# First expert's low parts moved to VectorE between the last logit sums, and other small moves

## The edit

There are three parts. First, the units of the first expert rotate through three banks (`unit_bank`); ScalarE writes ReLU straight into the high part, and VectorE takes the low part from the bank (`hidden_low`) in a loop that makes two logit sums after each unit. `choose` comes after the low part of unit 12, `ranks` after that of unit 14; `rank_sums` goes behind unit 14 on TensorE. GpSimd has no work in these units. Second, `keep_busy` multiplies the identity with itself, after GpSimd's constants are set, and 5 times at the start in place of 8. Third, the low part of the third piece (`W2`) goes ahead of that of the last x (`X3`) on VectorE.

```diff
-        FIRST_DVE = order("... X2 C3 X3 W2")
+        FIRST_DVE = order("... X2 C3 W2 X3")
-        AT_START = 8
+        AT_START = 5
+        CHOSEN = TC * E // 2
+        def unit_bank(t, k):
+            return (h1_ps + (acc_ps[2],))[(0, 1, 0)[k] if k < 3 else (2, 1, 0)[k % 3]] if is_first(t) else h1_ps[k % 2]
 # gpsimd
-            for k in range(UNITS):
-                pool.wait_ge(h1_hi_set, k + 1)
-                low_part = pool.tensor_tensor(... ALU.subtract)
-                low_part.then_inc(h1_lo_set, 1)
 # scalar, first_hidden(k)
-                if k >= 2:
-                    act.wait_ge(h1_lo_set, k - 1)
-                act.activation(h_act[:, k % 2, 0:HALF], h1_ps[k % 2][:, 0:HALF], ACT.Relu).then_inc(h1_kept, 1)
-                act.activation(hid_hi[...], h_act[:, k % 2, 0:HALF], ACT.Copy).then_inc(h1_hi_set, 1)
+                act.activation(hid_hi[...], unit_bank(FIRST, k)[:, 0:HALF], ACT.Relu).then_inc(h1_hi_set, 1)
 # scalar, loop over units
-            logits_exp(LAST)
+                if k == CHOSEN + 1:
+                    logits_exp(LAST)
 # vector
-            for x in range(TC * E):
-                if x % 2 and x // 2 < TURNS - KC:
-                    rows_low(FIRST, KC + x // 2)
-                logit_sum(LAST, x)
-            choose(LAST)
-            ranks(LAST)
+            for k in range(UNITS):
+                hidden_low(FIRST, k)
+                if 1 <= k <= TURNS - KC:
+                    rows_low(FIRST, KC + k - 1)
+                for x in range(2 * k, min(2 * k + 2, TC * E)):
+                    logit_sum(LAST, x)
+                if k == CHOSEN:
+                    choose(LAST)
+                if k == CHOSEN + 2:
+                    ranks(LAST)
 # tensor, unit(t, k)
-                elif k >= 2:
-                    pe.wait_ge(h1_kept, k - 1)
+                elif k >= 3:
+                    pe.wait_ge(h1_lo_set, k - 2)
+                    if k == 3:
+                        pe.wait_ge(row_copied, TC * TILES)
+                elif k == 2:
+                    pe.wait_ge(h1_lo_set, 1)
 # tensor, keep_busy and start
-                    pe.matmul(gate_ps[:, 0:P], zeros[:, :], zeros[:, :], start=True, stop=True)
-            pe.wait_ge(consts_set, 1)
+                    pe.matmul(gate_ps[:, 0:P], ident[:, :], ident[:, :], start=True, stop=True)
+            pe.wait_ge(consts_set, POOL_CONSTS)
             keep_busy(AT_START)
 # tensor, loop over units
+                if k == CHOSEN + 2:
+                    rank_sums(LAST)
-            result(0, 0, lambda f: rank_sums(LAST) if f == 3 else None)
+            result(0, 0)
```

More of the change, by code:

```diff
@@ L263, in linear_attention_moe_moe @@
         xd_turned, xd_hi_set, xd_lo_set = sem("xd_turned"), sem("xd_hi_set"), sem("xd_lo_set")
-        h1_summed, h1_kept, h1_hi_set, h1_lo_set = (sem(x) for x in ("h1_summed", "h1_kept", "h1_hi_set", "h1_lo_set"))
+        h1_summed, h1_hi_set, h1_lo_set = (sem(x) for x in ("h1_summed", "h1_hi_set", "h1_lo_set"))
         y_summed, y_parted = sem("y_summed"), sem("y_parted")
@@ L275, in order @@
             return [(word[0],) + tuple(int(n) for n in word[1:].split(".")) for word in text.split()]
-        FIRST_DVE = order("H0 M0 H1 A0 M1 A1 B0 M2 Q0 B1 H2 C0 Q1 A2 B2 H3 C1 M3 Q2 A3 X0 W0 C2 B3 X1 Q3 X2 C3 X3 W2")
+        FIRST_DVE = order("H0 M0 H1 A0 M1 A1 B0 M2 Q0 B1 H2 C0 Q1 A2 B2 H3 C1 M3 Q2 A3 X0 W0 C2 B3 X1 Q3 X2 C3 W2 X3")
         FIRST_ACT = order("E0 K0 E1 E2 K1 W0 C0 D0 W1 K2 X0 C1 D1 W2 E3 X1 C2 D2 K3 W3 X2 D3 C3 W4 X3 S0")
@@ L682, in _ @@
                 tile(u)
-            for k in range(UNITS):
-                s, f = k // FC2, k % FC2
-                pool.wait_ge(h1_hi_set, k + 1)
[L687 to L692, removed]
-                low_part.then_inc(h1_lo_set, 1)
             for g in range(TC):
@@ L862, in first_hidden @@
                 act.wait_ge(h1_summed, k + 1)
-                if k >= 2:
-                    act.wait_ge(h1_lo_set, k - 1)
-                else:
-                    act.wait_ge(out_summed, TC * (FC * TILES - 1))
-                act.activation(h_act[:, k % 2, 0:HALF], h1_ps[k % 2][:, 0:HALF], ACT.Relu).then_inc(h1_kept, 1)
                 act.wait_ge(out_summed, TC * FC * TILES)
-                act.wait_ge(h1_kept, k + 1)
-                act.activation(hid_hi[:, f, HALF * s:HALF * (s + 1)], h_act[:, k % 2, 0:HALF], ACT.Copy).then_inc(h1_hi_set, 1)
+                act.activation(hid_hi[:, f, HALF * s:HALF * (s + 1)], unit_bank(FIRST, k)[:, 0:HALF], ACT.Relu).then_inc(h1_hi_set, 1)
             def hidden(t):
@@ L1146, in rows_low, with hidden_low @@
                                   ALU.subtract).then_inc(xd_lo_set, 1)
+            def hidden_low(t, k):
+                s, f = k // FC2, k % FC2
+                ps = unit_bank(t, k)
+                dve.wait_ge(h1_hi_set, UNITS * t + k + 1)
+                main = min(HALF * (s + 1), MAIN) - HALF * s
+                low_part = dve.scalar_tensor_tensor(out=hid_lo[:, f, HALF * s:HALF * s + main], in0=ps[:, 0:main], scalar=0.0,
+                                                    in1=hid_hi[:, f, HALF * s:HALF * s + main].bitcast(F32), op0=ALU.max,
+                                                    op1=ALU.subtract)
+                if main < HALF:
+                    low_part = dve.scalar_tensor_tensor(out=hid_lo_rest[:, f, :], in0=ps[:, main:HALF], scalar=0.0,
+                                                        in1=hid_hi[:, f, MAIN:SLOTS].bitcast(F32), op0=ALU.max,
+                                                        op1=ALU.subtract)
+                low_part.then_inc(h1_lo_set, 1)
             def hidden(t):
                 for k in range(UNITS):
[L1150 to L1160, removed]
+                    hidden_low(t, k)
                     if k < KC:
@@ L1451, in unit @@
                 slots = slice(HALF * s, HALF * (s + 1))
-                product(h1_ps[k % 2][:, 0:HALF], [(w1_cols(w1_hi, c, f), w1_cols(w1_lo, c, f), xd_hi[:, c, slots], xd_lo[:, c, slots])
+                product(unit_bank(t, k)[:, 0:HALF], [(w1_cols(w1_hi, c, f), w1_cols(w1_lo, c, f), xd_hi[:, c, slots], xd_lo[:, c, slots])
                                                   for c in range(KC)], ready).then_inc(h1_summed, 1)
@@ L1492, in keep_busy @@
                 for _ in range(n):
-                    pe.matmul(gate_ps[:, 0:P], zeros[:, :], zeros[:, :], start=True, stop=True)
-            pe.wait_ge(consts_set, 1)
+                    pe.matmul(gate_ps[:, 0:P], ident[:, :], ident[:, :], start=True, stop=True)
+            pe.wait_ge(consts_set, POOL_CONSTS)
             keep_busy(AT_START)
-            pe.wait_ge(consts_set, POOL_CONSTS)
             pe.wait_ge(dve_consts, DVE_CONSTS)
```

## The program it belongs to

```python
q_s = exp(q - max(q, -1)); q_s /= sum(q_s, -1) + 1e-9
k_s = exp(k - max(k, 2));  k_s /= sum(k_s, 2) + 1e-9
x = q_s @ (k_s^T @ v)                       # 2304 rows of 512
x = (sigmoid(x @ w_gate) * (x @ w_val)) @ w_out
logits = x @ w_route                        # 8 experts
e = argmax(logits); gate = softmax(logits)[e]
# each token takes the next place of its expert, up to 576 places
h = relu(disp[e] @ w1[e]); y = h @ w2[e]
out[token] = gate * y[e, place]
```

## Where the time went without the edit

| what | before |
|---|---|
| median of 3 runs | 745.84 us (744.94 to 746.13) |
| profiled execution: its time, its span | 744.49 us, 742.5 us |
| PE busy, of the span | 729.1 us (98%) |
| DVE busy | 369.2 us (50%) |
| ACT busy | 287.5 us (39%) |
| POOL busy | 263.5 us (35%) |
| DVE, POOL busy from 524 to 544 us | 20.0 us, 15.4 us |
| longest wait of PE for data | 2.2 us, for the gathered rows of the second expert |

### Profiler output for the unedited kernel

How to read it: one execution, slowest core, us unless ns; L and a number is a source line. 1 busy time by engine, 2 the same in 40 slices (tenths; PEclk the granted TensorE clock), 3 DMA queues, 4 the chain that set the end, 5 groups by cost and what they waited for, 6 DMA issues and landing times.

```text
span 742.5 us, 11697 instructions
## 1 busy us (share of the span) xinstructions
PE 729.1 (98%) x4378; PEld 660.3 (89%) x4378; DVE 369.2 (50%) x863; ACT 287.5 (39%) x489; POOL 263.5 (35%) x240
## 2 busy tenths in 40 slices
PE   8999999999999999999999999999998999999996
PEld 6898999999899989999999989998987988988984
DVE  7656424542566546674355338623873533433521
ACT  4757552112334354344311231433633433423432
POOL 3578631222324334242222122351565431511212
PEclk9999999999999999999999999999999999999999
DMA  9981059940111121110100011331106451442231
GB/s 251 324 271 33 17 115 36 255 115 1 44 49 49 49 55 54 53 43 17 43 1 1 1 43 58 114 97 27 43 1 208 158 181 56 140 159 89 74 127 49
DMA packets 51014, 64.96 MB, mean 87 GB/s; under 512 B 12692, under 2 KB 39320, under 8 KB 50840
## 3 DMA queue, kind: packets, MB, share of 16 engines
q1 hardware_dynamic: 46808, 54.87, 28.3%
q0 software_dynamic: 4160, 9.48, 4.1%
HBM read 49.33 MB, written 15.00 MB: 87 GB/s over the span
## 4 chain that ended last, share of the span: by engine, by line
PE 90%; DMA 2%; DVE 2%; POOL 2%; issue 1%; ACT 1%; SPq 1%; DVEq 0%; POOLq 0%; ACTq 0%
PE val_ps L1250 9%; PE val_ps L1252 9%; PE val_ps L1251 9%; PE gate_ps L1250 8%; PE gate_ps L1252 8%; PE gate_ps L1251 8%; PE acc_ps L1357 7%; PE acc_ps L1359 7%; PE acc_ps L1358 7%; PE acc_ps L1477 3%; PE acc_ps L1476 3%; PE acc_ps L1475 3%; PE attn_ps L1286 1%; PE rank_ps L1315 1%; PE misc_ps L1315 1%
## 5 line engine op out<-in xcount | busy, mean ns | idle before, releaser
L663 POOL TENSOR_TENSOR h_lo<-h_act,h_hi 128x384 fp32r<-128x384 f32 x72 | 86.8, 1206 | 259.1 <-ACT h_hi L841 259.1
L841 ACT ACTIVATE h_hi<-h_act 128x384 fp32r<-128x384 f32 x72 | 37.8, 525 | 224.8 <-DVE h_act L1129 224.7
L1129 DVE TENSOR_TENSOR h_act<-val_ps,h_act 128x384 f32<-128x384 f32 x71 | 39.5, 557 | 166.6 <-PE val_ps L1252 166.5
L1062 DVE SCALAR_TENSOR_TENSOR product_buf<-row_buf,wr_all 128x512 bf16<-128x512 f32 x144 | 115.8, 843 | 4.0 <-ACT row_buf L813 3.8
L1250 PE MATMUL val_ps<-x_hi,wv_hi 128*128 128x384 f32 x280 | 96.0, 343 | 0.0
L1252 PE MATMUL val_ps<-x_hi,wv_lo 128*128 128x384 f32 x280 | 94.1, 336 | 0.0
L1250 PE MATMUL gate_ps<-x_hi,wg_hi 128*128 128x384 f32 x276 | 93.9, 340 | 0.0
L1251 PE MATMUL val_ps<-x_lo,wv_hi 128*128 128x384 f32 x280 | 93.9, 335 | 0.0
L1252 PE MATMUL gate_ps<-x_hi,wg_lo 128*128 128x384 f32 x276 | 92.6, 335 | 0.0
L1251 PE MATMUL gate_ps<-x_lo,wg_hi 128*128 128x384 f32 x276 | 92.4, 335 | 0.0
L1357 PE MATMUL acc_ps<-wo_hi,h_hi 128*128 128x512 f32 x216 | 88.8, 411 | 0.0
(11 more groups left out here) (256 smaller groups left out, 1522.8 us busy)
## 6 DMA issues: line engine op xcount, KB each, us to landing
w_raw<-in_moe_w SPq DMA_DIRECT2D x36, 512.0 KB, 5.2
moe_rows<-row_buf SPq DMA_DIRECT2D x18, 256.0 KB, 2.4
out_rows<-zeros SPq DMA_DIRECT2D x1, 4608.0 KB, 24.4
v_buf<-in_v SPq DMA_DIRECT2D x28, 144.0 KB, 3.5
k_buf<-in_k SPq DMA_DIRECT2D x13, 288.0 KB, 3.4
wg_raw<-in_moe_w_gate SPq DMA_DIRECT2D x6, 512.0 KB, 10.8
wv_raw<-in_moe_w_val SPq DMA_DIRECT2D x6, 512.0 KB, 11.9
wo_raw<-in_moe_w_out SPq DMA_DIRECT2D x6, 512.0 KB, 11.7
```

Source lines behind the costliest of these rows:

```text
L663: pool.tensor_tensor(h_lo[:, s, :], h_act[:, s, :], h_hi[:, s, :].bitcast(F32), ALU.subtract).then_inc(h_lo_set, 1)
L841: act.activation(h_hi[:, s, :], h_act[:, s, :], ACT.Copy).then_inc(h_hi_set, 1)
L1062: dve.scalar_tensor_tensor(out=product_buf[:, x % 2, :], in0=row_buf[:, g, :], scalar=1.0, in1=wr_all[:, e, :], op0=ALU.mult, op1=ALU.mult ...
L1129: dve.tensor_tensor(h_act[:, s, :], val_bank(u, f)[:, 0:T], h_act[:, s, :], ALU.mult).then_inc(gated, 1)
```

## On the chip

Faster: a run takes 0.53% less time than it did.

| | before | after |
|---|---|---|
| median, 9 runs each | 746.15 us (744.94 to 749.11) | 743.06 us (742.25 to 744.67) |
| ratio, after to before | | 0.9947, 95% interval 0.9933 to 0.9962 |
| profiled execution: time, span | 744.49, 742.5 us | 743.41, 741.8 us |
| longest wait of PE for the gathered rows | 2.17 us | none |

The interval stands for 2.8 to 5.0 us of gain; 1.5 us were forecast. The two profiled spans lie only 0.7 us apart, and the profiled execution of before, at 744.49 us, is shorter than all nine, so where the rest comes from has to be found in other executions. The spread of the times says so too: before covers 4.2 us, after 2.4 us.

The account below looks back on a forecast made before the run. TensorE was taken to bound the kernel nearly everywhere; net 0.9 us at the second expert's turn, 0.5 us from identity products and 0.1 us from the third piece gave 745.84 - 1.5 = 744.3 us, range 742.3 to 746.2 us.

Parts of the forecast that it names:

- the wait of TensorE for the second expert's gathered rows: Before the second expert's first turn: 2.17 us, the only place where the change can win.
- the sums grow short when GpSimd is idle: First expert's logit sums on VectorE: all 24 take 0.61 us start to start, 14.6 us instead of about 24.
- A low part of full width: VectorE, ahead of the choice: about 0.38 us each for the first eight of 13 added low parts.
- the places came 3.5 us earlier: Chain to the second expert's rows: places ready near 548.8 us instead of 550.84 us, 2.0 us earlier.
- the new wait of 1.3 us at the rank sums: TensorE behind unit 14, ending near 544.2 us: rank sums wait about 1.3 us for the choice, near 545.5 us.
- a net of 0.9 us: At the second expert's first turn: 2.2 us of wait removed less 1.3 us of new wait.
- 0.5 us from the identity products: Kernel's start on TensorE: identity products may bring full pace earlier; up to 2 us possible, 0.5 us counted.
- the 0.1 us for the third gate piece's low part going first: VectorE's order at the start: the third piece's change was counted as 0.1 us of gain.
- The rival that did not come: First expert's units: VectorE falls behind TensorE's 1.6 us, low-part waits stall TensorE; 747.4 us, chance of slower 0.12.

## Afterwards

### Why the forecast had the direction and not the size

The forecast said 744.3 us, 1.5 us under 745.84 us; the kernel took 743.06 us, and the ratio of 0.9947 (0.9933 to 0.9962) stands for 2.8 to 5.0 us.

**The main cause.** The gain is the wait of TensorE for the second expert's gathered rows, 2.17 us before and none after, with the clock that is lost behind it in a part of the executions. The part of the change in the first expert's units alone gives the ratio 0.9939 (0.9918 to 0.9960), as much as the whole change. With the units as after, but the places' scatter pushed back until TensorE waited 3.0 us again, the kernel took 750.35 us instead of 743.11 us with a smaller push that brought no wait back. Between the two profiles lie 7.3 us: 3.0 us are that wait, 2.8 us the slower stretch behind it, and 1.5 us another wait, for ScalarE, that the push brought too.

**Right: the sums grow short when GpSimd is idle.** The forecast put the slow logit sums (1.29 us) down to GpSimd's low parts beside them and gave 0.61 us from start to start to all 24. They do start 0.61 us apart, with GpSimd at 0.0 us busy in the 20 us where it had 15.4 us. A low part of full width lets the next instruction start 0.37 us later, where 0.38 us were forecast. With work put back on GpSimd behind the places, a small VectorE step beside it took 1.00 us instead of 0.17 us, so GpSimd's part in this is shown. Not forecast: the steps of the choice shrank too (0.63 to 0.18 us for one of them, 1.97 to 1.04 us for all), which is most of why the places came 3.5 us earlier, not 2.0 us.

**Wrong in size: the new wait of 1.3 us at the rank sums.** The rank sums (sums over tokens on TensorE, from which the places follow) stand behind the first expert's unit 14. The forecast let unit 14 end 1.3 us ahead of the choice and took that off the gain, for a net of 0.9 us. The rank sums started 0.36 us after the last product of the unit, where products are 0.13 us apart: 0.2 us. The choice was done in 1.0 us, not in 2.0 us, as above. Even the 0.2 us did not show in the end: TensorE reached the second expert's turn as early as before (57.59 us behind the first expert's first turn, against 59.75 us less 2.17 us), and the whole 2.2 us were won. With the units' part alone a wait of 0.4 us was left of it.

**Missed: the wait costs the clock as well.** The forecast priced the wait at its length. In two of four profiles in which TensorE waited 2.1 to 2.6 us, the granted clock fell behind the wait: with only the order of two low parts at the start changed, it was 0.83 and 0.74 on average over the stretches of 4 us from 570 and from 574 us (in part at the lower of its two levels, 1.2 GHz), products took 0.63 us instead of 0.39 us, and the way from the turn to the end took 172.90 us instead of 171.31 us. That is 1.6 us. In the profile of the kernel before that the forecast was read from, it had not happened. The Trainium skill, "TensorE: Matmul & The Clock Gate", section "HAM oscillation — how this bites in real kernels", tells of this for longer waits: while TensorE waits for a transfer its clock falls to half, and the work behind the wait starts slow. The trace agrees in two of the four profiles, with 0.63 against 0.39 us for the same product, behind waits of 2.10 and 2.56 us; behind 2.17 and 2.18 us it did not come. 2.2 us and 1.6 us make 3.8 us in such an execution and 2.2 us in another, and the measured 2.8 to 5.0 us fit a mix. Filling the wait with products that nobody needs, the transfers unchanged, moved the median by 1.2 us (746.40 against 747.61 us), but its ratio of 0.9988 (0.9971 to 1.0005) does not exclude zero. The mean clock of the single executions is the better sign: it was 0.996 or less in 37 of 57 of the kernel before (median 748.15 us, against 746.72 us for the others) and in 2 of 12 with the wait filled. That these 37 lost it behind this wait is likely, but not seen in a trace of each. One part stays open: with the wait filled the kernel was still 3.3 us slower than one with the units as after and no wait in the same comparison (743.11 us), and the profiles account for 2.1 us of that.

**Wrong: 0.5 us from the identity products.** Alone they give 1.0003 (0.9981 to 1.0026). The forecast expected full pace earlier, and in the profile of the whole change it did come: six records took 0.83 us at 9 us where zeros took 1.49 us. But TensorE then waited 0.7 us for ScalarE, the granted clock was 0.50 from 10 to 20 us, and the 24 products took 1.51 us as before. In the profile of the identity products alone the six took 1.49 us as well. No gain is shown; 0.5 us lie within the interval, as do the 0.1 us for the third gate piece's low part going first, which alone gives 0.9984 (0.9965 to 1.0004).

**The rival that did not come.** The forecast named one way to a loss, VectorE falling behind the units. It did not happen: TensorE has no wait for a low part in the first expert. VectorE's two sums and one low part, 1.6 us, kept pace with a unit's 1.6 us.

**The range.** 743.06 us lies inside 742.3 to 746.2 us, but the range was built on 745.84 us from three runs; nine runs gave 746.15 us, and later comparisons 747.4 to 747.6 us for the same kernel. In gain the range's lower end stood for 3.5 us, and the ratio's interval reaches from 2.8 to 5.0 us, so much of it lies beyond.

### What to carry to other kernels

Price a wait of TensorE at its length and at what the clock does behind it, and look at more than one profile before taking it for harmless: a kernel whose times spread widely may be losing the clock in some executions, and the mean granted clock of each execution can tell. Elementwise work on GpSimd beside VectorE's two-input work is not free even where GpSimd itself is on no critical path; moving it to VectorE can leave VectorE no busier than it was. When one branch of a chain is made shorter, look which branch comes last now: here the places came 3.5 us earlier, but the list of further experts then came later than the places' scatter, and the gather started only 2.8 us earlier.

### What the runs showed of the hardware

- After waits of 2.17 and 2.18 us the granted clock stayed at 1.00; after waits of 2.10 and 2.56 us it fell. The length of the wait alone doesn't tell. Behind 2.98 us it read 0.50 over the next 4 us.
- In the kernel before the granted clock reads 1.00 from 10 to 20 us, though the same 24 products take 1.51 us there and 0.87 us from 20.10 us on. In the kernel after it reads 0.50 in the same stretch, at the same 1.51 us, and with the identity products alone 0.71. Over the first 20 us the durations are the better witness.
- Identity products at the start reached full pace early in one profile and not in another: two records took 0.39 us at 8.33 us in the kernel after, and 0.63 us at 7.98 us with the identity products alone, as the zeros did at 7.66 us in the kernel before.
- A VectorE step on 128x8 elements from two SBUF inputs took 1.00 us beside a subtraction on GpSimd and 0.17 us with GpSimd idle; one on 128x3 elements, with one input, 0.94 and 0.17 us.
